# Second dense products five slots behind the first ones, diagonal products joined, key products moved beside other small products

**Profile.** One profiled execution on the slowest core, in us unless ns is written; L12 is line 12 of the kernel. 1 busy time (PEld: TensorE's weight loads), 2 busy tenths in 40 slices (PEclk: granted clock), 3 DMA queues, 4 the chain that ended last, 5 costly groups with the idle time before them and its releaser, 6 DMA issues.

```text
span 801.1 us, 28740 instructions
## 1 busy us (share of the span) xinstructions
PE 768.9 (96%) x12073; PEld 703.8 (88%) x12073; DVE 567.4 (71%) x1503; ACT 359.8 (45%) x1024; POOL 110.5 (14%) x287
## 2 busy tenths in 40 slices
PE   5968999999999999999999999999999999999996
PEld 3547898999889999899999999999999989999996
DVE  7988888778577786778877687754423577777762
ACT  3733533534335343443434535253443555555551
POOL 1000000001010010101001010010102144344453
PEclk9989999999999999999999999999999999999999
DMA  8772121222312223122230211211015446666610
GB/s 286 231 239 69 29 74 49 89 68 68 96 29 68 69 68 101 42 68 75 69 95 23 68 49 67 69 43 48 22 48 172 133 135 210 234 209 206 208 30 32
DMA packets 48094, 79.83 MB, mean 100 GB/s; under 512 B 5840, under 2 KB 35498, under 8 KB 47968
## 3 DMA queue, kind: packets, MB, share of 16 engines
q1 hardware_dynamic: 44544, 73.07, 28.3%
q0 software_dynamic: 3424, 4.93, 2.1%
HBM read 67.05 MB, written 13.19 MB: 100 GB/s over the span
## 4 chain that ended last, share of the span: by engine, by line
PE 70%; issue 10%; DVE 8%; DMA 5%; POOL 5%; ACT 1%; POOLq 1%; SPq 0%; DVEq 0%; ACTq 0%
PE psum L1071 9%; PE psum L1047 9%; PE psum L1073 8%; PE psum L1072 8%; PE psum L1048 8%; PE psum L1049 8%; DMA out<-kv_t,ids_all 4%; PE psum L904 3%; DVE bp L1409 3%; PE psum L966 2%; PE psum L870 2%; PE psum L951 2%; PE psum L924 2%; POOL idle L703 2%; PE psum L1020 2%
## 5 line engine op out<-in xcount | busy, mean ns | idle before, releaser
L1047 PE MATMUL psum<-xt_hi,w_hi 128*128 128x256 f32 x768 | 225.3, 293 | 2.3 <-DVE xt_lo L1585 1.0
L1048 PE MATMUL psum<-xt_lo,w_hi 128*128 128x256 f32 x768 | 217.1, 283 | 0.0
L1049 PE MATMUL psum<-xt_hi,w_lo 128*128 128x256 f32 x768 | 216.9, 282 | 0.0
L1223 ACT ACTIVATE h_raw<-psum 128x256 f32<-128x256 f32 x192 | 73.6, 383 | 309.8 <-PE psum L1049 308.3
L1475 DVE TENSOR_TENSOR h_lo<-h_raw,h_hi 128x256 fp32r<-128x256 f32 x192 | 81.5, 425 | 147.5 <-ACT h_hi L1224 146.9
L1047 PEld LDWEIGHTS psum<-xt_hi,w_hi 128*128 128x128 f32 x768 | 144.8, 189 | 9.7 <-issue 2.2
L1049 PEld LDWEIGHTS psum<-xt_hi,w_lo 128*128 128x128 f32 x768 | 145.7, 190 | 0.0
L1048 PEld LDWEIGHTS psum<-xt_lo,w_hi 128*128 128x128 f32 x768 | 145.1, 189 | 0.0
L1071 PE MATMUL psum<-w_hi,h_hi 128*128 128x394 f32 x384 | 138.3, 360 | 1.1 <-DVE h_lo L1475 1.1
L1073 PE MATMUL psum<-w_hi,h_lo 128*128 128x394 f32 x384 | 131.1, 341 | 0.0
L1072 PE MATMUL psum<-w_lo,h_hi 128*128 128x394 f32 x384 | 131.1, 341 | 0.0
(11 more groups left out here) (188 smaller groups left out, 1083.7 us busy)
## 6 DMA issues: line engine op xcount, KB each, us to landing
kq_t<-kq SPq DMA_DIRECT2D x24, 512.0 KB, 3.3
bp<-moe_w SPq DMA_DIRECT2D x24, 512.0 KB, 4.8
kv_t<-kv SPq DMA_DIRECT2D x24, 384.0 KB, 3.1
bp<-moe_w SPq DMA_DIRECT2D x24, 384.0 KB, 4.0
kd<-kq SPq DMA_DIRECT2D x20, 256.0 KB, 3.3
x_table<-x_sb SPq DMA_DIRECT2D x13, 392.0 KB, 3.1
out<-x_sb SPq DMA_DIRECT2D x12, 384.0 KB, 3.5
dg<-moe_w SPq DMA_DIRECT2D x8, 384.0 KB, 3.9
```

Of the source, the lines that this page charges most:

```text
L1047: m(out, hi, x_hi, start=first, stop=False)
L1048: m(out, hi, x_lo, start=False, stop=False)
L1049: return m(out, lo, x_hi, start=False, stop=last)
L1223: a_.activation(h_raw[i % 2][:, :], up_ps[i % 2][:, 0:G2], ACT.Silu)
```

**Starting point.**

| | before |
|---|---|
| time, median of 3 runs | 803.75 us (803.52 to 808.16) |
| the profiled execution: time, span | 802.89 us, 801.1 us |
| PE busy, whole span | 768.9 us (96%) |
| DVE, ACT, POOL busy | 567.4, 359.8, 110.5 us |
| PE busy, stretch 280 to 320 us | 40.00 of 40.00 us |
| PE busy, stretch 80 to 120 us | 38.13 of 40.00 us |
| granted TensorE clock, from 80 us on | 1.00 |

**Reference program.**

```python
def _attn_ref(q, k, v, beta):                       # q, k, v: (4, 8, 768, 48)
    k_n = k / (np.linalg.norm(k, axis=-1, keepdims=True) + 1e-06)
    for t in range(S):
        y[:, :, t] = einsum('bhd,bhde->bhe', q[:, :, t], state)
        v_old = einsum('bhde,bhd->bhe', state, k_n[:, :, t])
        state = state + bt * einsum('bhd,bhe->bhde', k_n[:, :, t], v[:, :, t] - v_old)
def _moe_ref(x, w_in, w_out):                       # (3072, 384) (384, 2048) (2048, 384)
    h = x @ w_in
    return (h * (1.0 / (1.0 + np.exp(-h)))) @ w_out
def _moe2_ref(x, w_skip, w_gate, w1, w2):           # 8 experts, 1024 wide; top-1 by w_gate
    # out = x; for rows with x @ w_skip > 0: x + prob * (relu(x @ w1[e]) @ w2[e])
```

**Patch.**

`down(i)` goes from slot 2i + 3 to slot 2i + 5, so the last two of a pair (not only the last one) run in the next pair, in slots 1 and 3; `x2` goes from slot 2 to slot 4. Two `diag` that stood in neighbouring slots (18 and 19, or 0 and 1) are both in the first of the two. The two `gram` of the pair's second later tile go from slots 27 and 30 to slots 24 (where `update` and `outputs` are) and 28 (where `rank` is); the mask of the first goes to slot 25. In the last round some route steps and the gather of the first rows come two slots later.

```diff
+        BEHIND = 5
-        GRAM_AT = {...}, {6: (2, 0), 12: (2, 1), 27: (3, 0), 30: (3, 1)}
+        GRAM_AT = {...}, {6: (2, 0), 12: (2, 1), 24: (3, 0), 28: (3, 1)}
+        MASK_BEHIND = {24: 25}
-        FIRST_AT = {1: 0, 8: 1, 28: 2}
+        FIRST_AT = {1: 0, 10: 1, 28: 2}
...
                             s["gram"](2 * p + n, a)
-                            if p:
+                            if p and at not in MASK_BEHIND:
+                                s["mask"](2 * p + n, a)
+                    if p:
+                        for x0, behind in MASK_BEHIND.items():
+                            n, a = GRAM_AT[1][x0]
+                            if at == behind and 2 * p + n < T:
                                 s["mask"](2 * p + n, a)
...
                     if p % 2 and x in (18, 19) and g + 2 < NQ:
-                        s["diag"](g + 2, x - 18)
-                        if x == 19:
-                            for e in range(2):
-                                s["evict"](g + 2, 0, e)
+                        for a in range(2):
+                            if x == 18:
+                                s["diag"](g + 2, a)
+                            else:
+                                s["evict"](g + 2, 0, a)
                     if p % 2 == 0 and p and x in (0, 1) and g + 1 < NQ:
-                        s["diag"](g + 1, 2 + x)
-                        if x == 1:
-                            for e in range(2):
-                                s["evict"](g + 1, 1, e)
+                        for a in range(2):
+                            if x == 0:
+                                s["diag"](g + 1, 2 + a)
+                            else:
+                                s["evict"](g + 1, 1, a)
...
                     if p >= 2:
-                        if x == 2:
+                        if x == BEHIND - 1:
                             s["x2"](p - 2)
-                        if x == ((15, 10)[p % 2] if p < NP else 4):
+                        if x == ((15, 10)[p % 2] if p < NP else 6):
                             s["choose"](p - 2)
-                        if x == (28 if p < NP else 5):
+                        if x == (28 if p < NP else 7):
                             s["rank"](p - 2)
-                        if x == (29 if p < NP else 6):
+                        if x == (29 if p < NP else 8):
                             s["place"](p - 2)
...
-                    if p >= 1 and x % 2 == 1 and x >= 3:
+                    if p >= 1 and x % 2 == 1 and x >= BEHIND:
                         for k in range(2):
-                            s["down"](p - 1, (x - 3) // 2, k)
-                    if p >= 2 and x == 1:
+                            s["down"](p - 1, (x - BEHIND) // 2, k)
+                    if p >= 2 and x % 2 == 1 and x < BEHIND:
                         for k in range(2):
-                            s["down"](p - 2, M1 - 1, k)
-            for a in range(2):
-                s["down"](NP - 1, M1 - 1, a)
+                            s["down"](p - 2, M1 - BEHIND // 2 + x // 2, k)
+            for i in range(M1 - BEHIND // 2, M1):
+                for a in range(2):
+                    s["down"](NP - 1, i, a)
```

More of the change, by code:

```diff
@@ L366, in program @@
                  18: ("carry", 3), 21: ("solve", 3), 24: ("update", 0), 26: ("keep", 0)}
-        GRAM_AT = {13: (2, 0), 19: (2, 1), 25: (3, 0)}, {6: (2, 0), 12: (2, 1), 27: (3, 0), 30: (3, 1)}
+        GRAM_AT = {13: (2, 0), 19: (2, 1), 25: (3, 0)}, {6: (2, 0), 12: (2, 1), 24: (3, 0), 28: (3, 1)}
+        MASK_BEHIND = {24: 25}
         LATER = 2
```

**Outcome.** The kernel now needs 2.4% more time.

| | before | after |
|---|---|---|
| time, median | 804.07 us (4 runs) | 823.67 us (821.33 to 825.39, 4 runs) |
| ratio, 95% interval | | 1.0242 (1.022 to 1.0263) |
| the profiled execution: span | 801.1 us | 821.5 us |
| PE busy, whole span | 768.9 us | 771.0 us |
| mean granted TensorE clock | 0.991 | 0.987 |

A forecast was written before the change was run, and what follows sets the result against it. It took TensorE as full between 80 and 600 us, so only its own stream or added waits move the end. 803.75 - 5 + 10 + 1, less some 2, gave 807.5 us, 8 times in 10 between 799 and 813 us.

The forecast's parts named there:

- +10 us for a new wait: First `down` of pairs 2 to 11: TensorE waits 1.0 us for `x2` behind the solve's copies, ten times, +10 us.
- -5 us for joined groups: `diag`, `gram` joined to other small products: saved dense/small switches, about 0.2 us per group, and some short waits, together -5 us.
- +1 us for a wait for the state: `gram` in slot 24: may wait for VectorE's state update, 0.1 us a pair, +1 us.
- -2 us for slack elsewhere: Other places: waits fall away when the other engines catch up during the new wait, some -2 us.
- -3.0 + 1 us: Moved `gram` in slots 24 and 28: some 3 us won by fewer switches, +1 us for the state wait.
- -1.6 us: Joined `diag`: eight fewer switches between dense and small products, about 0.2 us each, 1.6 us back.

**Why the prediction was wrong: the new wait was right, the costs of the joins were put at nothing.**

The prediction said 807.5 us, from +10 us for a new wait, -5 us for joined groups, +1 us for a wait for the state and -2 us for slack elsewhere. Measured were 823.67 us against 804.07 us, +19.6 us. 10 to 11 us of it are the new wait, which was forecast; most of the rest are costs of the joined and moved groups, which were not.

1. **The main cause is the copy of the dense sums, `x2`, which now stands behind the eight copies of the solve in ScalarE's order; this was predicted, and rightly.** The first of the dense second products (`down`) of pairs 2 to 11 waits for it, ten times, 8.8 us listed. With the later second products alone the kernel took 817.32 us, +13.0 us, and its ten waits add up to 9.2 us. The prediction had 1.0 us for each, 10 us. From the start of one `down` to the next (3.34 us instead of 2.24 us) a wait of 0.92 us costs 1.10 us, so the ten come to 10 to 11 us of the 19.6 us: the term was at most 1 us too small. With VectorE making the copy in the changed kernel, and two of its other steps moved out of the way, the ten waits shrank from 8.8 to 1.1 us, but waits of the solve for VectorE grew to 5.5 us and the kernel took 822.56 us; so no run shows the changed kernel without the cost.

2. **The step that failed is the -5 us as the whole effect of the joins.** It counted the saved switches between dense and small products and put everything else that the moves do at nothing, but for 1 us of waiting for the state. The saving itself is in the trace: behind other small products a key product adds 0.60 us, alone it added 0.79 us. But the moved key products alone cost +6.6 us (810.95 us) where the prediction had -3.0 + 1 us. The wait for the state was sized rightly (1.3 us in two pairs). What was missing is VectorE's order: its mask of 1.66 us came to stand ahead of the `xt_lo` for which the small products of `rank` wait (eight times, 3.0 us in all), the second mask ahead of the steps that give `slot` and `h_lo` (three waits of 0.9 us in the changed kernel, four of 0.9 us with the key products moved alone). The prediction had followed the order of ScalarE but not that of VectorE. With the first mask behind the step that gives `xt_lo` and the second key product back in its slot, those waits went and others of 0.3 to 0.5 us for `h_lo` came; that kernel took 810.85 us. So an order of VectorE that would win the switches was not found, and what the move costs beyond these waits is open. (1.6 us of the profiled execution with the key products moved alone lie ahead of 73.12 us, where they do nothing yet.)

3. **The joined diagonal products alone cost +3.2 us (807.55 us, 95% interval of the ratio 1.0008 to 1.0067) where -1.6 us was predicted.** Standstills inside rows of small products grew: 2.03, 1.75 and 1.12 us in the changed kernel, 1.76 and 0.97 us with the join alone, against 0.85 and 0.53 us at the same two places before. By themselves they did not cost the 3.2 us: in the profiled execution with the join alone the saved switches made up for them (span 801.5 us, 801.1 us before). The loss is in seven other executions, whose mean clock is lower: spans of 804.5 to 811.4 us at 0.984 to 0.993, against 801.2 to 801.9 us at 0.994. The two longest, 809.7 and 811.4 us, are those with the lowest clock (0.988 and 0.984); what lengthened the rest is open, as the kernel before has spans of 800.3 to 806.0 us at 0.990 to 0.995. The traces show a transfer of the instruction queue of 0.02 MB between 100 and 101 us and between 206 and 207 us, shortly before TensorE goes on at 102.52 and 208.73 us. The same holds for all fourteen standstills of this kind in the kernel before, the changed one and the three with one part alone, joined groups or not: TensorE goes on 2.2 to 3.3 us after such a transfer began. That the products outran the supply of instructions is what this suggests; no run varied the supply, so it is argued, not shown.

   The Trainium skill, page Runtime: NRT & Kernel Launch, section "Instruction fetch mechanics", says that an engine's instruction buffer is refilled in blocks of 16 KiB, which is 256 instructions, and that the cost of a refill is mostly hidden. The trace agrees with the size (96 transfers, 1.57 MB). If the refill is what these groups waited for, it was not hidden there.

4. **The clock fell at two of the standstills.** The granted clock was 0.82, 0.75 and 0.79 in three stretches of 8 us in which it had been 1.00 before, which is TensorE at 1.2 instead of 2.4 GHz for part of them, and dense matmuls started 0.21 instead of 0.12 us apart; by these starts about 3.5 us. The first fall came at 101.2 us, within the standstill of 2.03 us and behind one of 1.04 us with small products between; the second at 210.4 us, 1.7 us after TensorE had gone on from the one of 1.75 us. None of the three parts alone showed a fall in this stretch in its profiled execution, but two of ten executions with the join alone had a mean clock of 0.984 and 0.988, lower than any of the kernel before, so the falls need not come of the parts together. They are also no main part of the loss: the execution of the changed kernel with a mean clock of 0.993, as high as in the kernel before (0.990 to 0.995), took 821.33 us, and the others, at 0.985 to 0.987, took 823.52 to 825.39 us. The prediction had no term for the clock.

5. **The -2 us for slack did not come.** Where TensorE is full, a new wait is paid in full. In the even pairs it took away 0.2 us waits ahead of the solve, no more.

A rough sum shows that the saved switches were there and were outweighed. In the changed kernel's trace the ten waits for the copy cost 10.3 us, those of `rank` for `xt_lo` 3.4, those of the next pair's first reads of the state for `slot` 2.9, the state 1.3, the longer standstills 3.1, the clock 3.5 and the longer last round 0.7 us; 1.3 us of older waits are gone. That is about 24 us, where the trace is 20 us longer from the first `up` on. The 4 us between are an estimate of what the joins won; 5 us had been predicted.

The three parts alone add up to 13.0 + 3.2 + 6.6 = 22.8 us, the whole is 19.6 us: the parts are nearly additive. The difference is no larger than the spread of the runs. Part of it may lie ahead of the first `up`, where none of the parts acts yet: against the kernel before it came 1.8 us later with the later second products alone and 1.6 us later with the key products moved alone, but only 0.3 us later in the changed kernel.

**What to carry to other kernels.**

When a step moves by a few slots in a shared schedule, write down for each engine what now stands ahead of it, not only for the one whose order you suspect: here ScalarE's order cost 10 to 11 us and the waits that VectorE's order made took more than the joins had saved. Price a wait from start to start, since a listed wait of 0.92 us cost 1.10 us. Joining groups of small products saves a switch of about 0.2 us, but a long row of them had standstills of 1 to 2 us here, and in some executions the clock fell at them. Run a changed kernel often enough to see this: with the join alone, three of ten executions showed no loss.

**What the runs showed of the hardware that was not expected.**

- Rows of 128 matmuls of 64x32, which start within 1.3 us, had a standstill of 1.1 to 2.0 us inside them in three of eight joined groups; in two rows of 64 with nine dense matmuls between them it was 0.85 us at most in the kernel before, and 1.15 us with the key products moved alone. At all fourteen such standstills TensorE went on 2.2 to 3.3 us after a transfer of the instruction queue began.
- The fall of the clock is not the same in each kernel with the same standstill: with the `diag` joined alone, a standstill of 1.76 us brought none in the profiled execution. Over the runs of that kernel the mean granted clock went from 0.994 to 0.984 as the span went from 801.2 to 811.4 us.
- VectorE's copy of 128x788 from PSUM took 0.97 us, ScalarE's 0.83 us.
